# Attention scan and two expert layers: a GpSimd check placed later, and 48 unread TensorE products placed first

## The diff under test

On GpSimd, the check of pass 3 (unit 1) moves from ahead of the three `general` calls of unit 0 to behind them. On TensorE, 48 products are put ahead of everything else. They start once the first weight piece has its high part and pass 0 has its last rotated k, multiply weights by weights, and write hps[0], which the first `hidden` overwrites; nothing reads them.

```diff
             for part in PARTS[2:]:
                 for n in range(CH):
                     turn_k(n, part)
-            check(CH)
             for c in range(CH):
                 chain = general(c, chain)
+            check(CH)
...
+            def warm_up(n):
+
+                pe.wait_ge(w_hi, 1)
+                pe.wait_ge(prep[0], dve_n("ks"))
+                for i in range(n):
+                    MM(hps[0][:, 0:TU], wa_h[:, i % 2, 0, :], wa_h[:, 0, :, :].rearrange("p k n -> p (k n)"), start=True, stop=True)
+
+            warm_up(48)
             pe.wait_ge(const_loaded, 48)
             for kind, c, i in BANKED[:n_banked("Y", CH, 0) - 5]:
                 attention(kind, c, i)
```

## The program it belongs to

```python
for t in range(S):                                  # batch 4, heads 8, S = 768, D = 48
    new_re = ar * S_re - ai * S_im                  # a_re, a_im scaled so that |a| < 0.999
    new_im = ar * S_im + ai * S_re
    S_re, S_im = new_re + k_t v_t^T, new_im
    y[:, :, t] = q_t S_re
x = y as (3072, 384)
h = x @ w_in;   x1  = (max(h, 0) + log1p(exp(-|h|))) @ w_out
h = x1 @ w2_in; out = where(h > 0, h, exp(min(h, 0)) - 1) @ w2_out
```

## Where the time went without the edit

| what | value |
|---|---|
| time, median of three | 1087.39 us |
| profiled execution, its own time | 1087.18 us |
| its span | 1085.1 us |
| PE busy | 953.3 us (88%) |
| DVE busy | 641.9 us (59%) |
| ACT busy | 558.7 us (51%) |
| POOL busy | 36.8 us (3%) |
| 300 to 1085 us: PE busy of 785.0 us | 771.27 us |
| last product of the rotated k of pass 0 (L861) ends on DVE | 51.8 us |
| first product on PE, a score of chunk 0 | 65.84 us |
| last product of chunk 2 (L1027) ends on PE | 103.7 us |
| first product of the first `project` | 129.35 us |
| granted clock over the profiled run | 0.968 |

### Profiler output for the unedited kernel

One profiled execution on the slowest core, in us unless ns is written; L12 is line 12 of the kernel. 1 busy time (PEld: TensorE's weight loads), 2 busy tenths in 40 slices (PEclk: granted clock), 3 DMA queues, 4 the chain that ended last, 5 costly groups with the idle time before them and its releaser, 6 DMA issues.

```text
span 1085.1 us, 16152 instructions
## 1 busy us (share of the span) xinstructions
PE 953.3 (88%) x6304; PEld 864.8 (80%) x6304; DVE 641.9 (59%) x1084; ACT 558.7 (51%) x893; POOL 36.8 (3%) x76
## 2 busy tenths in 40 slices
PE   0046559969999989999999999999999999999998
PEld 0035558869889989899999999888888888888886
DVE  6835476668677786777874457544534434444443
ACT  8425474664686667867664367532434233242332
POOL 0120010010100101001010000000000000000000
PEclk9996698989999999999999999999999999999999
DMA  7462072081370823707135035200101010010000
GB/s 259 141 126 72 6 87 97 19 150 59 52 161 19 147 70 49 167 20 116 56 47 84 1 110 162 65 1 1 59 1 59 1 33 25 1 59 1 30 1 30
DMA packets 35681, 71.67 MB, mean 66 GB/s; under 512 B 4208, under 2 KB 20720, under 8 KB 35568
## 3 DMA queue, kind: packets, MB, share of 16 engines
q1 hardware_dynamic: 32304, 60.90, 21.7%
q0 software_dynamic: 3264, 9.44, 6.4%
HBM read 42.01 MB, written 9.44 MB: 47 GB/s over the span
## 4 chain that ended last, share of the span: by engine, by line
PE 72%; DMA 10%; DVE 7%; issue 5%; ACT 4%; POOL 1%; SPq 0%; ACTq 0%; DVEq 0%; POOLq 0%
PE hps L1054 10%; PE acc L1074 10%; PE hps L1056 10%; PE hps L1055 10%; PE acc L1076 10%; PE acc L1075 10%; DMA kT<-kq 8%; PE aps L1005 5%; PE aps L1034 4%; PE aps L1027 2%; POOL kT L563 1%; PE aps L1009 1%; ACT L590 1%; DMA kT<-t_d 1%; DMA stage<-w_in_dram 1%
## 5 line engine op out<-in xcount | busy, mean ns | idle before, releaser
L898 DVE SCALAR_TENSOR_TENSOR sp<-hps,sp 128x384 f32<-128x384 f32 (+1 forms) x224 | 136.3, 608 | 60.8 <-ACT sp L684 51.7
L691 ACT ACTIVATE sp<-hps 128x512 f32<-128x512 f32 x96 | 57.5, 599 | 222.4 <-PE hps L1056 222.4
L909 DVE TENSOR_SCALAR gh<-sp 128x512 fp32r<-128x512 f32 x96 | 41.0, 427 | 202.1 <-PE acc L1076 202.1
L1005 PE MATMUL aps<-qT,kT 96*128 96x128 f32 x384 | 59.9, 309 | 98.7 <-DMA kT<-kq 89.1
L1005 PEld LDWEIGHTS aps<-qT,kT 96*128 96x128 f32 x384 | 56.9, 221 | 101.6 <-issue 90.9
L1074 PE MATMUL acc<-gh,wb_h 128*128 128x384 f32 x384 | 134.5, 350 | 3.1 <-DVE gl L912 2.3
L1076 PE MATMUL acc<-gh,wb_l 128*128 128x384 f32 x384 | 128.8, 336 | 0.0
L1075 PE MATMUL acc<-gl,wb_h 128*128 128x384 f32 x384 | 128.7, 335 | 0.0
L1074 PE MATMUL acc<-gh,wa_h 128*128 128x512 f32 x288 | 112.0, 389 | 0.0
L1075 PE MATMUL acc<-gl,wa_h 128*128 128x512 f32 x288 | 112.0, 389 | 0.0
L1076 PE MATMUL acc<-gh,wa_l 128*128 128x512 f32 x288 | 112.0, 389 | 0.0
(11 more groups left out here) (131 smaller groups left out, 2026.2 us busy)
## 6 DMA issues: line engine op xcount, KB each, us to landing
stage<-w_in_dram SPq DMA_DIRECT2D x16, 384.0 KB, 4.0
stage<-w_out_dram SPq DMA_DIRECT2D x16, 384.0 KB, 3.4
vs<-v_in_dram SPq DMA_DIRECT2D x24, 224.0 KB, 2.9
qq<-qT_in_dram SPq DMA_DIRECT2D x8, 576.0 KB, 4.0
kq<-kT_in_dram SPq DMA_DIRECT2D x8, 576.0 KB, 5.2
y<-y_sb SPq DMA_DIRECT2D x24, 192.0 KB, 7.0
x_in<-y SPq DMA_DIRECT2D x6, 768.0 KB, 5.5
out_dram<-y_sb SPq DMA_DIRECT2D x18, 256.0 KB, 2.3
```

The lines of the kernel that those rows point to most:

```text
L898: V.scalar_tensor_tensor(whole, hps[g % 3][:, 0:width(u)], 0.0, whole, ALU.max, ALU.add).then_inc(g_sum, 1)
L1005: last = MM(ps[:, h * P:(h + 1) * P], kT[0:D2, i * HG + h, at_time(c)], qT[0:D2, i * HG + h, at_time(c)], start=True, stop=True)
```

## Measured

The kernel now needs 1.2% less time.

The kernel after took 1074.48 us (median of five, 1073.16 to 1075.25) where the kernel before took 1087.36; the ratio is 0.9883, with a 95% interval of 0.9864 to 0.9902. The profiled execution after took 1075.25 us, with a span of 1073.1 us against 1085.1.

The account below looks back on a forecast made before the run. PE was taken to bound the kernel from 300 us (771.27 us busy of 785.0), so an earlier start should reach the end whole. The move's 8.5 to 9.5 us off led to 1078 us, range 1073 to 1082.5.

Parts of the forecast that it names:

- That PE's wait of 16.68 us was GpSimd's order: Behind chunk 2, from 103.70 us: PE idles 16.68 us for x_final, which GpSimd passes only after unit 1's flags.
- That ScalarE would be the next bound: After unit 1's exponential, at 114.95 us: first softplus follows at once, 8.7 us earlier; second without PE wait, about 0.9 more.
- What this was to give back: Hidden step 3 and first project at the low clock after PE idles until about 117 us: about 1 us back in part.
- The sum of the move: Moved check, softplus gains less the low clock's cost: 8.5 to 9.5 us off.
- That the products would leave the scores as they were: Ahead of the first scores: 48 products end near 63 us, clock falls within about 1.4 us, scores run as before.
- up to 3 forecast for that case: Chunk 0, if the clock raised by the products holds: a gain of up to 3 us.
- The term that was mis-sized: The 48 unread products at the start: scores expected as before, no gain unless the clock holds.

## Looking back

### Why the prediction was right, and what it left out

The main cause of the measured outcome is the moved check. Where GpSimd's check of unit 1 stood ahead of the calls that release the layers for unit 0, the first step of the layers waited for flags of unit 1, which VectorE finished only at 114.2 us. Chunk 2 had been done since 103.7, and PE stood idle for 16.68 us. With the move alone, the kernel took 1077.09 us where the kernel before took 1086.22, 9.2 us by the ratio, out of the 12.7 us that the ratio of the whole change gives.

- **That PE's wait of 16.68 us was GpSimd's order:** right. The wait is gone in every kernel with the check behind those calls, and is 16.6 to 16.9 us in every one without.
- **That ScalarE would be the next bound:** right. Its first softplus follows the exponential of unit 1 at once. With the move alone it started 8.62 us earlier (8.7 forecast); in the profile of the whole change 7.6 us earlier, as its chunks had started 0.9 us late. The second softplus followed without a wait, worth another 1.0 us (0.9 forecast). PE's idle time only moved to the fourth `hidden` step, 8.61 us, and that step and the first `project` began at the low clock, products 0.32 us apart where the high clock has 0.17, as forecast. What this was to give back, about 1 us in part, didn't show: with the move alone, the first transfer of unit 1 still left 9.67 us earlier.
- **The sum of the move, 8.5 to 9.5 us:** measured 9.2 by the ratio, with 6.6 to 11.9 as its interval, and 8.64 in the two profiles by the first transfer of unit 1, or 6.7 against a second profile of the kernel before. The two profiles of that kernel differ by 1.9 us there, so the agreement to tenths of a us is in part luck.
- **That the products would leave the scores as they were:** right in the result, wrong in a size. The clock didn't fall within 1.4 us but about 3.3 us after the last product, 1.2 us ahead of the scores. With 70 products in place of 48 it held, the 16 scores took 1.95 us in place of 3.75, and chunk 0 gained 2.6 us (up to 3 forecast for that case). The Trainium skill, "TensorE: Matmul & The Clock Gate", section "What's actually happening", puts it so: "the default state is throttled, and activity releases the throttle"; the traces agree, as even the first scores of the kernel before, where the record still shows 1.00, took the 3.75 us of the low clock.
- **The term that was mis-sized: the products were counted as nothing, and gave about 2.7 us.** Alone they made the kernel faster by 0.25% (0.10 to 0.41%), and in products of 16 columns alone by 0.31% (0.15 to 0.46%). The clock that they raise isn't the reason: products of 16 columns ran at the pace of the low clock throughout and gained as much within the intervals, and with 48 products the scores behind them ran as before. What the runs show in its place lies some 300 us later. The products lengthen TensorE's list of instructions, and a block of code, taken to be TensorE's, is loaded 2 us ahead of SyncE's issue of three transfers of unit 4 instead of on it. The issue took 1.85 to 1.86 us in place of 2.90 to 2.99; ScalarE's wait of 1.2 to 1.5 us for a transfer of the same unit went, PE's stall of 2.2 to 2.5 us fell to 0.9, and the stretch got 2.2 to 2.5 us shorter. A stretch of unit 5 got 0.8 us shorter, where another block had moved as well; that the block is the cause there is argued, not shown. Both longer waits are there in two traces of the kernel before and absent in all five traces with added products. That a block within the issue goes with a slow issue holds in all eight traces: 12 of 56 such issues took over 1.88 us, and these 12 are the ones with a block within them.

Together 9.2 and 2.7 us make 11.9 of the 12.7; the forecast of 1078 us lacked the second, and ended 3.5 us above the measured 1074.48.

What stays open: how a code block delays SyncE's issue (that they fall together is shown, the place where they meet is not), that the block is TensorE's, and whether the same number of instructions without busy time on TensorE would do the same, since products of 16 columns still took 216 ns each. Some 0.6 us of the two spans' difference behind 568 us has no cause named.

### What to carry to other kernels

On an engine that works through a list in order, a wait for the next stage's data must not stand ahead of a release that the present stage waits for, however cheap the work itself: here 0.38 us of GpSimd cost 9 us. A burst to raise TensorE's clock has to run up to the work it is for: here one that ended 4.5 us ahead of the scores left them at 3.75 us, and one that ran up to them brought them to 1.95. And a gain of some 0.3% from added instructions may be a matter of where code blocks fall: read also the stretches far behind the edit before crediting the gain to its purpose. With 70 products in place of 48 the slow issue was at another unit again.

### What the hardware showed that was not expected

- SyncE issued three transfers in 1.85 to 1.88 us, and in 2.13 to 3.18 us in the 12 of 56 cases where a code block of 0.02 MB was loaded within the issue. In the slowest case of the kernel before, the DMA engines' share in the third us was 0.37 where the fast issue has 1.09.
- The 48 products with 16 columns took 10.38 us, those with 384 columns 9.93 us. That they are alike comes from the clock: with 16 columns the weight loads took 333 ns each to the end, the pace of 1.2 GHz, and were busy for 10.31 us. With 384 columns all but the first ones took 188 ns, the pace of 2.4 GHz. So short products kept TensorE busy for 10 us here, and it stayed at the low clock.
- The record of the granted clock reads 1.00 from the span's start, while the first scores ran at the pace of 0.50 (3.75 us; those of chunk 1 took 3.78 us at a recorded 0.50). In these traces, as long as no change of the clock has been recorded, the pace of the products tells more than the number.
